# FFN and experts in one program: the first expert slot beside the last tile's gate and the table

**Trace summary.** How to read it: one execution, slowest core, us unless ns; L and a number is a source line. 1 busy time by engine, 2 the same in 40 slices (tenths; PEclk the granted TensorE clock), 3 DMA queues, 4 the chain that set the end, 5 groups by cost and what they waited for, 6 DMA issues and landing times. The chain is left out here.

```text
span 826.4 us, 15691 instructions
## 1 busy us (share of the span) xinstructions
PE 733.5 (89%) x4201; PEld 603.7 (73%) x4202; DVE 484.8 (59%) x1137; ACT 383.2 (46%) x822; POOL 240.8 (29%) x241
## 2 busy tenths in 40 slices
PE   3889899898997899999999997199999989999982
PEld 2677777777776688888888875078888878887871
DVE  3788888888883676676757564635431156253413
ACT  3667778778772223232322432145432255354335
POOL 0655646656555221322222242001100001010102
PEclk9999999999998999999999999599999999999996
DMA  6463554635500030000000022557161058071610
GB/s 156 108 151 87 134 123 91 157 94 121 136 17 9 8 97 32 26 13 26 22 16 26 13 77 78 173 211 269 56 226 52 26 180 306 29 256 41 233 35 9
DMA packets 33956, 80.97 MB, mean 98 GB/s; under 512 B 4785, under 2 KB 8881, under 8 KB 33905
## 3 DMA queue, kind: packets, MB, share of 16 engines
q1 hardware_dynamic: 29808, 69.58, 29.4%
q0 software_dynamic: 3520, 9.74, 3.1%
q10 hardware_dynamic: 576, 1.06, 0.4%
HBM read 68.51 MB, written 13.69 MB: 99 GB/s over the span
## 5 line engine op out<-in xcount | busy, mean ns | idle before, releaser
L1319 POOL DMA_INDIRECT out<-moe_y,moe_token x25 | 29.1, 1166 | 274.0 <-ACT moe_y L1348 273.5
L293 ACT CAST att_pt_hi<-att_t_ps 128x512 fp32r<-128x512 f32 (+2 forms) x128 | 58.0, 479 | 52.7 <-PE att_t_ps L504 49.4
L1405 DVE TENSOR_TENSOR moe_ht_lo<-moe_ht_ps,moe_ht_hi 128x1024 fp32r<-128x1024 f32 x25 | 30.6, 1222 | 87.9 <-ACT moe_ht_hi L1342 87.9
L374 DVE TENSOR_REDUCE att_neg_max<-att_s_ps 128x1 f32<-128x512 f32 (+3 forms) x112 | 57.0, 532 | 37.8 <-PE att_s_ps L480 22.1
L1486 PE MATMUL moe_h_ps<-w_hi,moe_x_hi 128*128 x168 | 69.0, 411 | 4.7 <-DVE moe_x_lo L1401 2.2
L485 PE MATMUL att_s_ps<-att_k_hi,att_q_st 128*128 128x512 f32 (+3 forms) x128 | 51.1, 399 | 22.8 <-DVE att_k_lo L390 12.4
L1518 PE MATMUL moe_y_ps<-w_hi,moe_ht_hi 128*128 x168 | 68.2, 406 | 2.2 <-DVE moe_ht_lo L1405 2.2
L381 DVE TENSOR_TENSOR att_pt_lo<-att_t_ps,att_pt_hi 128x512 fp32r<-128x512 f32 (+2 forms) x128 | 67.3, 546 | 1.8 <-ACT att_pt_hi L293 1.4
L226 POOL TENSOR_TENSOR att_q_st<-att_q_raw,att_q_st 64x1152 fp32r<-64x1152 f32 x15 | 39.9, 2662 | 96.6 <-DVE att_q_st L386 96.6
L1486 PE MATMUL moe_h_ps<-w_lo,moe_x_hi 128*128 x168 | 66.9, 398 | 0.0
L1486 PE MATMUL moe_h_ps<-w_hi,moe_x_lo 128*128 x168 | 66.8, 397 | 0.0
(11 more groups left out here) (235 smaller groups left out, 1955.2 us busy)
## 6 DMA issues: line engine op xcount, KB each, us to landing
w_raw<-in_w SPq DMA_DIRECT2D x64, 512.0 KB, 5.9
att_k_raw<-in_kT SPq DMA_DIRECT2D x32, 288.0 KB, 4.7
att_q_raw<-in_qT SPq DMA_DIRECT2D x32, 288.0 KB, 4.4
moe_x_row<-routed SPq DMA_DIRECT2D x25, 258.0 KB, 3.2
att_v_raw<-in_v SPq DMA_DIRECT2D x32, 160.0 KB, 3.4
att_w_raw<-in_w_in SPq DMA_DIRECT2D x8, 256.0 KB, 4.0
att_w_raw<-in_w_out SPq DMA_DIRECT2D x8, 256.0 KB, 3.8
routed<-ffn_padding SPq DMA_DIRECT2D x4, 258.0 KB, 4.5
```

What stands on the lines that cost most here:

```text
L293: done = nc.scalar.copy(dst(pt_hi), src)
L374: done = v.tensor_reduce(neg_max[:, b, c:c + 1], score[u][:, c0:c0 + min(P * (i + 1), SEQ)], AX_X, ALU.max, negate=True)
L1319: g.indirect_dma_start(out, bass.IndirectOffsetOnAxis(ap=token[:, k:k + 1], axis=0), y[:, k % 2], None, bounds_check=TOKENS - 1, oob_is_er ...
L1405: v.tensor_tensor(ht_lo[:, :], ht_ps[:, :], ht_hi[:, :].bitcast(F32), ALU.subtract).then_inc(ht_lo_ready, 1)
```

**Starting point.**

- median of 3 runs: 830.97 us (828.3 to 831.09)
- the profiled execution: 828.27 us, span 826.4 us
- busy share of the span: PE, DVE, ACT, POOL: 89%, 59%, 46%, 29%
- TensorE products of the experts (x168 for each of six kinds): 21 slots of 48 products
- weights of the experts (64 loads): 512 KB each, 5.9 us to landing

**Reference program.**

```python
# feed-forward (2304 tokens, 512 -> 1024 -> 512)
h = x @ w_in
e = np.exp(h - h_max); sm = e / (e.sum(-1) + 1e-9); solu = h * sm
x = (layernorm(solu) * g_ln) @ w_out
# experts
logits = x @ w_gate
e_idx = np.argmax(logits, axis=1)
gate_w = softmax(logits)[np.arange(N), e_idx]
eom = 1 / (1 + np.exp(-(x @ w_output_gate)))
for e in range(E):
    mask = e_idx == e
    out[mask] = gate_w[mask, None] * eom[mask, e, None] * (np.maximum(x[mask] @ w1[e], 0) @ w2[e])
```

**Change tried.** The two programs become one, with the same engines' streams running on. The rows of the first slot are the first 128 rows of token 0's expert from tiles 0 to 15; they are loaded as soon as those tiles are scattered. If fewer than 128 are there, the expert's later rows are placed behind a gap (`gap`), and for that one more spare slot is kept (`SPARE = E`, 26 slots). Each region's first 128 rows are filled with padding early, before the first scatter. The split of w1 moves from tiles 14 to 17 to tiles 4 to 7; that of w2 goes ahead of the gate of the last tiles. The first slot's products stand in TensorE's order between the steps of the last tile's gate, and its second product while the table is built; one subtraction of it (`h_low(0)`) stands inside the table's steps on VectorE. The slot's tiles in PSUM are those of the feed-forward layer.

```diff
-SPARE = E - 1
+SPARE = E
@@ sync (new)
+            for e in range(E):
+                sp.dma_start(routed[e * REGION:e * REGION + P, :], padding[:, :]).then_inc(ready, 16)
...
+            sp.wait_ge(x_lo_ready, TILES)
+            for half in (0, 1):
+                sp.wait_ge(scattered[half], 16 * FROZEN)
+            region = routed[0:E * REGION, :].rearrange("(e r) n -> e r n", r=REGION)
+            sp.dma_start(x_row[:, 0], region[bass.ds(e, 1), 0:P, :].rearrange("e r n -> (e r) n")).then_inc(rows_in[0], 16)
             pad(sp, 0)
...
+            sp.wait_ge(tabled, TABLED)
...
+            for s in range(1, UNROLL):
+                load_rows(s, s, first=True)
@@ gpsimd
-            with pool.Fori(1, TILES // 2 - 1) as t:
+            two_tiles(1)
+            two_tiles(2)
+            low_w1((0, 1))
+            two_tiles(3)
+            low_w1((2, 3))
+            with pool.Fori(4, TILES // 2 - 1) as t:
                 two_tiles(t)
-            low_w1((0, 1))
             scatter(TILES - 4, 0)
             invert_std(TILES - 1, 1)
-            low_w1((2, 3))
             scatter(TILES - 3, 1)
@@ scalar
             step(TILES - 2, 0)
             step(TILES - 1, 1, grow=False)
+            act.wait_ge(h_ready, TILES)
+            for c in W2_CHUNKS:
+                act.wait_ge(raw_in[c], 16)
+                nc.scalar.copy(w2_hi[:, 0, c % FIRST_W1, :], w_raw[:, c, :]).then_inc(high, 1)
             gate_copy(TILES - 2, 0)
             gate_exp_steps(TILES - 2, 0)
+            x_high(0, 0)
             finish_row(TILES - 1, 1)
             gate_copy(TILES - 1, 1)
             gate_exp_steps(TILES - 1, 1)
+            relu(0)
             pad(act, 1)
-            act.wait_ge(pads_stored[1], 16 * E // 2)
+            h_high(0)
+            slot_scale(0, 0, first=True)
+            act.wait_ge(tabled, TABLED)
+            x_high(1, 1)
@@ vector
+                if type(i) is int and i == TILES - 2:
+                    dve.wait_ge(first_masked, 1)
+                    v.tensor_scalar(gap[:, :], g_ps[:, 3 * E:4 * E], -1.0, float(P), ALU.mult, ALU.add).then_inc(frozen, 1)
...
+                    v.tensor_tensor(region_start[:, :], region_start[:, :], gap[:, :], ALU.add).then_inc(frozen, 1)
...
             gate_choice(TILES - 2, 0)
             gate_place(TILES - 2, 0)
+            for c in W2_CHUNKS:
+                dve.wait_ge(high, c + 1)
+                v.tensor_tensor(w2_lo[:, 0, c % FIRST_W1, :], w_raw[:, c, :], w2_hi[:, 0, c % FIRST_W1, :].bitcast(F32),
+                                ALU.subtract).then_inc(low, 1)
+            x_low(0, 0)
             gate_choice(TILES - 1, 1)
             gate_place(TILES - 1, 1)
...
             done(v.tensor_tensor(slot_no[:, TILES:SLOTS], slot_no[:, TILES:SLOTS], small[:, 0, 0:SPARE], ALU.subtract))
+            h_low(0)
@@ tensor
-            down(TILES - 1, 1, middle=lambda: rank(TILES - 2, 0))
-            gate_turn(TILES - 1, 1)
-            gate_logits(TILES - 1, 1)
-            rank(TILES - 1, 1)
-            pe.wait_ge(gate, GATE * TILES)
...
+            def first_up(pieces):
+                if pieces[0] == 0:
+                    pe.wait_ge(sx_lo_ready, 1)
+                for piece in pieces:
+                    n, k = divmod(piece, DC)
+                    for a, (xs, ws) in enumerate(((sx_hi, w1_hi), (sx_hi, w1_lo), (sx_lo, w1_hi))):
+                        done = t.matmul(sh_ps[:, n * 512:(n + 1) * 512], xs[:, 0, k * P:(k + 1) * P],
+                                        ws[:, 0, k, n * 512:(n + 1) * 512],
+                                        start=(k == 0 and a == 0), stop=(k == DC - 1 and a == 2))
...
+            def rank_and_rows():
+                rank(TILES - 2, 0)
+                turn_x(0, 0)
+
+            gate_turn(TILES - 2, 0)
+            gate_logits(TILES - 2, 0)
+            down(TILES - 1, 1, middle=rank_and_rows)
+            pe.wait_ge(low, CHUNKS // 2)
+            first_up(range(0, 2))
+            gate_turn(TILES - 1, 1)
+            first_up(range(2, 4))
+            gate_logits(TILES - 1, 1)
+            first_up(range(4, 8))
+            rank(TILES - 1, 1)
+            turn_h(0)
+            pe.wait_ge(gate, GATE * TILES)
+            t.matmul(g_ps[:, 0:E], ones_b[:, :], seen_b[:, :], start=True, stop=True).then_inc(counted, 1)
+            first_down()
+            pe.wait_ge(tabled, TABLED)
             turn_x(1, 1)
-            for s in range(UNROLL):
+            slot_up(1, 1)
+            turn_x(2, 2)
+            for s in range(1, UNROLL):
                 slot(s, s)
```

More of the change, by code:

```diff
@@ L593, with load_chunk, slot_buffers, sb @@
 COL_TOKEN, COL_FACTOR = D, D + 1
-SPARE = E - 1
+SPARE = E
+UNROLL = 4
 SLOTS = TILES + SPARE
 DUMP = E * REGION
-def solu_and_route(nc, w_gate, w1, w2, w_raw, routed, xT, win_hi, win_lo, wout_hi, wout_lo, table, const, exp_w):
+CHUNK = 1024
+CHUNKS = (DC * F + FC * D) // CHUNK
+W1_CHUNKS, W2_CHUNKS = range(CHUNKS // 2), range(CHUNKS // 2, CHUNKS)
+FIRST_W1 = CHUNKS // 2
+def load_chunk(sp, w1, w2, w_raw, e, c, loaded, place=None):
+    if c < CHUNKS // 2:
+        src = w1[bass.ds(e, 1), c].rearrange("a p n -> (a p) n")
+        sp.dma_start(w_raw[:, c if place is None else place, :], src).then_inc(loaded, 16)
+    else:
+        k = 2 * (c - CHUNKS // 2)
+        src = w2[bass.ds(e, 1), k:k + 2].rearrange("a k p n -> (a p) k n")
+        sp.dma_start(w_raw[:, c, :].rearrange("p (k n) -> p k n", k=2), src).then_inc(loaded, 16)
+def slot_buffers(nc, ctx):
+    def sb(name, shape, dt):
+        return ctx.enter_context(nc.sbuf_tensor("moe_" + name, shape, dt))
+    return {"x_row": sb("x_row", [P, UNROLL, ROW], F32), "x_hi": sb("x_hi", [P, 2, D], F32R),
+            "x_lo": sb("x_lo", [P, 2, D], F32R), "hid": sb("hid", [P, F], F32), "ht_hi": sb("ht_hi", [P, F], F32R),
+            "ht_lo": sb("ht_lo", [P, F], F32R), "y": sb("y", [P, 2, D], F32), "token": sb("token", [P, 4], U32),
+            "factor": sb("factor", [P, 4], F32)}
+def solu_and_experts(nc, w_gate, w1, w2, w_raw, routed, out, xT, win_hi, win_lo, wout_hi, wout_lo, table, const, exp_w,
+                     slot_sb):
     ident = const["ident"]
-    w1_hi, w1_lo = exp_w["w1_hi"], exp_w["w1_lo"]
+    w1_hi, w1_lo, w2_hi, w2_lo = (exp_w[n] for n in ("w1_hi", "w1_lo", "w2_hi", "w2_lo"))
     raw_in, high, low = exp_w["raw_in"], exp_w["high"], exp_w["low"]
@@ L675, in each_expert @@
             return x.unsqueeze(1).broadcast_to([1, SLOTS, E])
+        first_sel = sb("first_sel", [P, P], BF16)
+        first_mask = sb("first_mask", [P, E], F32)
+        gap = sb("gap", [P, E], F32)
+        region_no = sb("region_no", [1, E], F32)
         alternate = sb("alternate", [1, E], F32)
@@ L684, in solu_and_route @@
         ordinal = sb("ordinal", [1, SLOTS + 1], F32)
-        small = sb("small", [1, 6, SLOTS], F32)
+        small = w_raw[0:1, 2, 0:6 * SLOTS].rearrange("p (a s) -> p a s", a=6)
         h_ps = psum("h_ps", [P, 2, F])
@@ L717, in pad, with hi_of, lo_of, read @@
                 eng.dma_start(routed[bass.ds(r, P), :], padding[:, :]).then_inc(pads_stored[half], 16)
+        def hi_of(c):
+            return exp_w["w1_hi" if c < FIRST_W1 else "w2_hi"], c % FIRST_W1
+        def lo_of(c):
+            return exp_w["w1_lo" if c < FIRST_W1 else "w2_lo"], c % FIRST_W1
+        x_row, sx_hi, sx_lo, hid, ht_hi, ht_lo, y, token, factor = (
+            slot_sb[n] for n in ("x_row", "x_hi", "x_lo", "hid", "ht_hi", "ht_lo", "y", "token", "factor"))
+        sh_ps, ht_ps = h_ps[:, 0], ct_ps
+        sx_ps, sy_ps = h_ps[:, 1, 0:D], h_ps[:, 1, D:2 * D]
+        rows_in = [sem(f"rows_in_{k}") for k in range(UNROLL)]
+        x_turned, sx_hi_ready, sx_lo_ready = sem("x_turned"), sem("sx_hi_ready"), sem("sx_lo_ready")
+        sh_ready, relu_ready = sem("sh_ready"), sem("relu_ready")
+        h_turned, ht_hi_ready, ht_lo_ready = sem("h_turned"), sem("ht_hi_ready"), sem("ht_lo_ready")
+        sy_ready, y_scaled = sem("sy_ready"), sem("y_scaled")
+        stored = [sem("stored_even"), sem("stored_odd")]
+        s_walked_v, s_walked_p, s_walked_s = sem("s_walked_v"), sem("s_walked_p"), sem("s_walked_s")
+        loaded = {}
+        def read(eng, what, slot, most, keep=True):
+            at = (id(eng), what, slot)
+            if type(slot) is not int:
+                return eng.value_load(table[0:1, what, bass.ds(slot, 1)], min_val=0, max_val=most)
+            if slot < UNROLL * whole or not keep:
+                return eng.value_load(table[0:1, what, slot:slot + 1], min_val=0, max_val=most)
+            if at not in loaded:
+                loaded[at] = eng.value_load(table[0:1, what, slot:slot + 1], min_val=0, max_val=most)
+            return loaded[at]
+        whole = (TILES - 1) // UNROLL
         block = ctx.enter_context(nc.Block())
@@ new lines, in _, with load_rows, load_weights @@
+            pad(sp, 0)
+            def load_rows(s, k, first=False):
+                if not first:
+                    sp.wait_ge(sx_lo_ready, s - UNROLL + 1)
```

(181 more changed lines are left out.)

269 lines of the change are left out of this document (36 added, 233 removed).

**Forecast.** The prediction took a serial chain at the FFN-experts seam (last gate, count, table, row load, half-clock first product) as the bound; -12.5 + 12.3 + 2.8 - 1 = +1.6 us gave 832.5 us, range 824 to 841.

**Outcome.** The kernel now needs 1.1% more time.

The change made the kernel slower: 838.67 us (838.56 to 838.88) against 830.6, a ratio of 1.0107 with a 95% interval of 1.009 to 1.0123. That is 8 us, where 1.6 had been forecast. The profiled executions took 838.68 and 828.27 us, their spans 836.8 and 826.4; the execution of before is the fastest of its kernel's four there, so the pair differs by 10.4 us.

What follows compares the result with a forecast made beforehand.

Steps and rivals of the forecast that it cites:

- a slot, 12.5 us: Seam between FFN and experts: one whole slot's products and transposes leave the path into TensorE's idle gap, about 12.5 us.
- the split holds up the gate: Before the last gate: four W2 copies on ScalarE cost about 3.3 us, four VectorE subtractions about 3.7 net.
- the two waits: TensorE: last down product behind the gate copy, about 3.3 us; first expert products behind the subtractions, about 3.7 net.
- TensorE's own work on that path: Between last gate and its rank: some 3.5 us of the 24 first products, plus 0.6 for three small operations.
- three small operations: On the path to the count and the rows: three small operations add 0.6 us.
- The subtraction inside the table: In the table on VectorE: one subtraction of the first slot adds 1.2 us before the rows.
- The 26th slot: At the kernel's end: one more skipped slot adds 2.8 us, as the last four took 11.2.
- The gain of 1 us from the barrier that goes and a warmer second slot: At the seam: the removed barrier and the warmer second slot together give back about 1 us.

**Why the prediction was right in direction and short in size.**

The forecast was +1.6 us, 832.5 us in a range of 824 to 841; 838.67 us was measured, 8 us more than before. The forecast leaned to the right side by little: a time within 0.5% was called likeliest (0.38), and slower came next (0.35). In the profiled pair, 10.4 us apart, the sum was off by 8.9 us, and that is with a gain of 3.5 us that it did not have. Beside errors of that size a forecast of 1.6 us decides little: that its sign came out right is partly luck.

The main cause. The count of the last tile came 30.1 us after ScalarE had scaled the last row but one (the result of the last tile but one), where it came 14.9 after it before. Two things together did that: the split of w2 (four ScalarE copies and four VectorE subtractions) was put ahead of the last tiles' gate, and TensorE's order put the first slot's products, which need a low part of its rows that stands behind that split on VectorE, ahead of the gate's own transposes. With the split alone moved to where ScalarE and VectorE stood idle, the delay was 18.3 us and the kernel took 831.84 us instead of 838.67. With the order alone undone, the split left in place, it was 21.4 us and 833.82 us. The first edit takes away 11.8 of the 15.2 us by which the delay had grown, and the second 8.7, more than all of it together: about 5 us of it need both, the products waiting for the split and the gate waiting for the products. With both edits, and 25 slots, the count came after 16.9 us, and 1.6 of the 2.0 that are left are twelve products at a lower clock (4.43 instead of 2.86 us).

Point by point:

- That a slot, 12.5 us, leaves the path was right, with a little less to it: from the first expert product behind the table to the fourth slot's first one the kernel needed 11.2 us less.
- That the split holds up the gate was right, and the two waits were sized a little too large: 3.3 and 3.7 us were forecast. TensorE waited 3.60 and 3.68 us, but at the same two places it had waited 0.68 and 0.78 before, so each grew by 2.9. The Trainium skill ("TensorE: Matmul & The Clock Gate", Part 2) has it that matmuls stay in program order. The trace agrees: the last gate's transposes ran at 520.62, though their rows were ready at 514.97.
- The term that failed is TensorE's own work on that path. It was taken at 4.1 us: 3.5 for what falls there of the first slot's 24 first products, which take 5.6 at the upper level of the clock, and 0.6 for three small operations. Without the two waits, 9.4 of the 15.2 us measured are left for it. Some 4 of them are clock: behind the waits the products ran partly at the lower of TensorE's two levels, 1.2 instead of 2.4 GHz. The mean granted clock from the row to the count was 0.77, and 0.92 before. Twelve down products took 4.43 us where twelve at the upper level take 2.86, and the 24 first products took 8.05 us where they took 5.7 with the split out of the way. For the 24 the wait and the low clock go together: three traces have the wait of 3.7 us in front of them and 7.9 to 8.1 us for them, two have neither. For the twelve it is not shown that the wait did it, since they took 4.4 us in two of three traces without it too. The rest is mainly the first slot's operations between the gate's steps, the last of them its eight transposes, behind which the count stood 1.1 us longer than before.
- The subtraction inside the table was priced at its own 1.2 us, and cost 4.2. It waited 2.98 us more for a ScalarE copy that stood behind the issue of four padding stores, 4.14 us. The prediction priced the operation but not what its input waits for in another queue. What this wait is worth in time is not shown: with the copy put before the stores it was gone from the trace, and the kernel took 839.45 us; in that execution a lower clock in two other places took the gain back.
- The 26th slot was priced at 2.8 us. With 25 slots the kernel took 835.39 us, 3.3 less (1.6 by the ratios to the kernel before), and the tail behind the last product was 4.0 us shorter. The term was near; the intervals of the two ratios overlap (1.006 to 1.0116 and 1.009 to 1.0123), so it is the trace that carries it. The tail of the changed kernel is 5.6 us longer than before, and 1.6 of it, behind the start of the last store, is open.
- The gain of 1 us from the barrier that goes and a warmer second slot was right in size and half right in its reason. From the finished table to the first product behind it it took 1.0 us less, but the second slot did not run warmer: 7.24 us for 24 products, where the first slot before had 7.37.
- Not foreseen at all: the feed-forward stage became 1.5 us shorter (below), what stands ahead of it, the attention, 2.0 us shorter, and the stretch from the fourth slot to the last product 1.2 us longer. The causes of the last two are open.

With the split in idle time, the copy before the stores and 25 slots, the kernel took 824.5 us, 0.5% faster than before. So the idea of the change is worth having, and its placement gave it back. It is not worth the full slot even so: with the split in idle time, 25 slots and the count put first it took 824.79 us. The count then came 3 us earlier, and the first slot's products behind it, partly at half clock, held up the second slot by 4.6.

Left open: why the clock fell in some executions and not in others over the same stretch (below), 1.6 us of the tail, and the 2.0 and 1.2 us just named.

**What to carry to other kernels.**

When work moves into an idle gap of one engine, cost the preparations that come with it on the other engines. Look up, on each queue, what they now stand in front of; here, idle time a few microseconds earlier on the same queue was the right place. In an in-order queue a product that waits holds up everything behind it, the critical chain's own steps included, so put a filler behind the steps that others wait for, or make sure that its inputs are there first. And price products behind a new wait of a few microseconds partly at half clock: here 24 of them took 8 us instead of 5.7 behind a wait of 3.7.

**What the hardware showed that was not expected.**

**VectorE held by GpSimd.** In the kernel before, a tiny VectorE operation near the end of the feed-forward took 2.34 us where its others take 0.23, and it ended together with a long GpSimd subtraction. VectorE with the TensorE product behind it, and GpSimd, kernel before:

```profile
497.49 2.34 DVE L947 TENSOR_SCALAR ffn_one_hot_b<-ffn_expert_no,ffn_chosen_f 128x8 bf16<-128x8 f32 x1
...
500.03 0.18 PE L1155 MATMUL ffn_g_ps<-ffn_one_hot_b,ffn_before_b 128*128 128x8 bf16 x1 [0.54 <-DVE ffn_one_hot L948]
```

```profile
495.11 4.70 POOL L799 TENSOR_TENSOR w_lo<-w_raw,w_hi 128x1024 fp32r<-128x1024 f32 x2
```

Ends: 499.83 and 499.81. The Trainium skill ("SBUF — State Buffer", Who interferes with whom) says that some VectorE operations, of this one's kind among them, and GpSimd can take a shared port pair for a whole instruction, and that the other blocks. The trace agrees with it, by those two ends. The change moved this split of w1 to the tiles 4 to 7, and the step disappeared: all 18 of these operations took 0.23 us. From the first GpSimd split of x to the last row but one the stage took 241.59 us (258.01 to 499.60) instead of 243.09, and 241.3 to 241.7 in the six other kernels with the change. How much of the 1.5 us is this step was not measured apart; TensorE waited 0.54 us for it directly.

**The clock.** The run with the split of w2 in idle time, and the one that also has the copy before the stores and 25 slots, have the same queues up to the first half of the last down product. From 500 us to those products TensorE stood idle twice in each of the two traces, for 0.78 us before its transposes and for 0.68 us before the logits. Yet the granted clock from 500 to 510 us was 1.00 in the first run and 0.83 in the second, and the same twelve products took 2.86 and 4.44 us. The first two lines are the run with the split alone, the last that with all three:

```profile
502.54 2.86 PE ffn_y_ps L1407 x12
```

```profile
500.00:510.00 10.00, 9.19 (x50) 7.46 (x51) 5.54 (x27) 2.55 (x7) 0.96 (x1) 1.00 0.23 79
```

```profile
500.00:510.00 10.00, 8.54 (x41) 6.74 (x41) 6.25 (x28) 2.45 (x6) 0.24 (x1) 0.83 0.17 53
```

So one profile of each kernel leaves some 1.5 us to the clock at each such place, and differences of that size need the timed runs.
